# The seam between the expert slots and the last stage: slots 23 to 29 written out under nested conditions, three products ahead of the last expert output, and the last 512 tokens stored in input order by SyncE

### What is the reference?

```python
def _moe_ref(x, modality_id, w_gate, modality_bias, w1, w2):   # N, D, E, F = 3072, 384, 8, 1024
    logits = x @ w_gate + modality_bias[modality_id]
    e_idx = np.argmax(logits, axis=1)
    ...
    for e in range(E):
        mask = e_idx == e
        ...
        h = np.maximum(x[mask] @ w1[e], 0.0)
        out[mask] = gate_w[mask, None] * (h @ w2[e])
    return out

def _moe2_ref(x, w1, w2, w3, w_out):                            # 384 -> 768 -> 384
    h = np.maximum(np.maximum(x @ w1, x @ w2), x @ w3)
    return h @ w_out

def reference(**kwargs):
    attn_out = _attn_ref(...)          # linear attention with a decaying state, 4 x 8 heads, 768 x 48
    x = attn_out as 3072 rows of 384
    x = _moe_ref(x=x, ...)             # each row goes through one of 8 experts
    return _moe2_ref(x=x, ...)
```

### What does the change do?

Every engine but SyncE gets slots 23 to 29 as written-out code, each under a condition inside the one before, so the first false one leaves them all. TensorE loads its two table values before the slots, and runs `three(0, 0, 0)` between the transposes of the last slot and its expert output; the third product of `three(0, 1, 0)`, which writes the bank of the expert output, waits for its copy. Only the first 20 tiles (`FRONT`) are compacted in expert order; the last four take their rows in input order, with positions from `pos_i`, and SyncE stores them with a plain DMA. The early gathers of the last stage wait for four more slots.

```diff
+FRONT = NT - GRP
...
             n_last = eng.value_load(tab[0:1, T_MISC, 1:2], min_val=NT - 1, max_val=MAXSLOT - 1)
-            with eng.If(n_last > NT - 1):
-                body(NT - 1, (NT - 1) % 2, (NT - 1) // 2, None)
-            with eng.Fori(NT // 2, NSLOT // 2) as jj:
-                for par in range(2):
-                    j = jj * 2 + par
-                    with eng.If(j < n_last):
-                        body(j, par, jj, None)
+            with ExitStack() as inner:
+                for j in range(NT - 1, MAXSLOT - 1):
+                    inner.enter_context(eng.If(n_last > j))
+                    body(j, j % 2, j // 2, None)
             return n_last
...
+            for t in range(FRONT, NT):
+                sp.wait_ge(o_copied, t + 1)
+                sp.dma_start(out[t * P:(t + 1) * P, :], o_sb[:, t % 2, :]).then_inc(o_stored[t % 2], 16)
             for c in range(2):
-                sp.wait_ge(o_stored[c], 16 * NT // 2)
+                sp.wait_ge(o_scattered[c], 16 * FRONT // 2)
+                sp.wait_ge(o_stored[c], 16 * GRP // 2)
...
             def slots_before(t):
-                return t + 1 + E
+                return t + 1 + E + GRP
...
-                for q in range(GRP):
-                    store(g, q)
                 if more:
+                    for q in range(GRP):
+                        store(g, q)
                     low((g + 1) * KF2, 0)
...
+                    if tile_is_last(g) and q >= 2:
+                        act.wait_ge(o_stored[q % 2], 16)
+                    else:
+                        wait_from_first(act, o_scattered[q % 2], g * 32 + q // 2 * 16)
...
+            n_front = totp[:, src, PAD + FRONT - 1, :]
...
-            dve.tensor_copy(cnt[:, 0, 2, EPAD:EPAD + E], n_e)
-            dve.scalar_tensor_tensor(out=pad_of[:, :], in0=cnt[:, 0, 0, EPAD:EPAD + E], scalar=float(P), in1=n_e,
+            dve.tensor_copy(cnt[:, 0, 2, EPAD:EPAD + E], n_front)
+            dve.scalar_tensor_tensor(out=pad_of[:, :], in0=cnt[:, 0, 0, EPAD:EPAD + E], scalar=float(P), in1=n_front,
                                      op0=ALU.mult, op1=ALU.subtract)
...
+            dve.tensor_copy(row_i[:, FRONT:NT], pos_i[:, FRONT:NT])
...
-            n_last = slots(pe, slot)
-            n_experts = pe.value_load(turn_tab[0:1, E:E + 1], min_val=1, max_val=E)
-            spar_last = pe.value_load(tab[0:1, T_MISC, 4:5], min_val=0, max_val=1)
-            turn_hidden(n_last)
-            expert_out(n_last, n_experts * PIECES, spar_last)
-
-            def three(g, f, par):
+            def three(g, f, par, y_left=None):
...
                 for m in range(3):
+                    if m == 2 and y_left is not None:
+                        pe.wait_ge(ey_copied, y_left)
+                        pe.nop(nofuse=True)
                     products(ps[:, MB + 3 * (f % 2) + m, :],
...
+            n_experts = pe.value_load(turn_tab[0:1, E:E + 1], min_val=1, max_val=E)
+            spar_last = pe.value_load(tab[0:1, T_MISC, 4:5], min_val=0, max_val=1)
+            n_last = slots(pe, slot)
+            turn_hidden(n_last)
             pe.wait_ge(m_split, M_PIECES + 1)
             pe.wait_ge(xlo, n_last + 2)
             pe.nop(nofuse=True)
             three(0, 0, 0)
-            pe.wait_ge(ey_copied, n_last + 1)
-            pe.nop(nofuse=True)
+            expert_out(n_last, n_experts * PIECES, spar_last)
```

More of the change, by code:

```diff
@@ L341, in attention_moe_kernel @@
         o_copied = sem("o_copied")
+        o_scattered = [sem("o_scattered%d" % c) for c in range(2)]
         o_stored = [sem("o_stored%d" % c) for c in range(2)]
@@ L648, in store @@
                 if not (isinstance(g, int) and g == 0):
-                    pool.wait_ge(o_stored[q % 2], g * 32 + q // 2 * 16 - 16)
+                    pool.wait_ge(o_scattered[q % 2], g * 32 + q // 2 * 16 - 16)
                     pool.nop(nofuse=True)
@@ L658, in store @@
                     in_=o_sb[:, q % 2, :], in_offset=None
-                ).then_inc(o_stored[q % 2], 16)
+                ).then_inc(o_scattered[q % 2], 16)
             n_stored = [pool.value_load(tab[0:1, T_MISC, 2 + c:3 + c], min_val=(NT - 1) // 2, max_val=NSLOT // 2)
@@ L862, in _, with tile_is_last @@
             h2_hi(0, 0)
+            def tile_is_last(g):
+                return isinstance(g, int) and g == NG - 1
             def out_tiles(g):
@@ L867, in out_tiles @@
                     act.wait_ge(o_done, tile + 1)
-                    wait_from_first(act, o_stored[q % 2], g * 32 + q // 2 * 16)
+                    if tile_is_last(g) and q >= 2:
+                        act.wait_ge(o_stored[q % 2], 16)
+                    else:
+                        wait_from_first(act, o_scattered[q % 2], g * 32 + q // 2 * 16)
                     act.activation(o_sb[:, q % 2, :], ps[:, OB + q % 2, 0:DM], ACT.Copy).then_inc(o_copied, 1)
@@ L1180, in compact_rows @@
             def compact_rows():
[L1182 to L1187, removed]
+                reached = row_f[:, 0:FRONT, :]
+                link(dve.tensor_tensor(reached, c_of[:, 0:FRONT].unsqueeze(2).to_broadcast([P, FRONT, E]),
+                                       cend[:, :].unsqueeze(1).to_broadcast([P, FRONT, E]), ALU.is_ge))
+                link(dve.tensor_tensor(reached, reached, pad_of[:, :].unsqueeze(1).to_broadcast([P, FRONT, E]), ALU.mult))
+                link(dve.tensor_reduce(row_s[:, 0:FRONT], reached, AX_X, ALU.add))
+                dve.tensor_tensor(row_i[:, 0:FRONT], row_s[:, 0:FRONT], c_of[:, 0:FRONT], ALU.add).then_inc(rows_ready, 1)
             def slot(j, par, jj, piece):
@@ L1478, in _ @@
             three(0, 0, 0)
-            pe.wait_ge(ey_copied, n_last + 1)
-            pe.nop(nofuse=True)
+            expert_out(n_last, n_experts * PIECES, spar_last)
             def group(g, par, more):
                 for f in range(1, KF2):
-                    three(g, f, par)
+                    three(g, f, par, n_last + 1 if isinstance(g, int) and g == 0 and f == 1 else None)
                     if more and f <= GRP:
```

### What does the profiler show before the change?

One profiled execution on the slowest core, in us unless ns is written; L12 is line 12 of the kernel. 1 busy time (PEld: TensorE's weight loads), 2 busy tenths in 40 slices (PEclk: granted clock), 3 DMA queues, 4 the chain that ended last, 5 costly groups with the idle time before them and its releaser, 6 DMA issues.

```text
span 749.3 us, 14984 instructions
## 1 busy us (share of the span) xinstructions
PE 673.0 (90%) x4632; PEld 586.1 (78%) x4633; DVE 294.2 (39%) x556; ACT 238.9 (32%) x525; POOL 288.2 (38%) x401
## 2 busy tenths in 40 slices
PE   1879999019999999999999799999999999999994
PEld 1758887017999999899999688988988988889883
DVE  7888997976333333633332123122032022131110
ACT  2746774305233333533332122122121121221210
POOL 8775781624222222233244043233233342342322
PEclk9989999558999999999999799999999999999998
DMA  7997992526222222623221001011010110101001
GB/s 179 259 263 215 296 287 111 180 77 204 70 64 63 63 63 63 209 64 85 65 64 54 13 11 32 28 37 32 33 33 22 42 32 11 47 26 32 22 0 43
DMA packets 31410, 65.44 MB, mean 87 GB/s; under 512 B 8544, under 2 KB 19936, under 8 KB 31360
## 3 DMA queue, kind: packets, MB, share of 16 engines
q1 hardware_dynamic: 16896, 36.04, 16.8%
q0 software_dynamic: 5824, 15.37, 6.9%
q10 hardware_dynamic: 8640, 13.40, 5.5%
HBM read 48.64 MB, written 16.15 MB: 86 GB/s over the span
## 4 chain that ended last, share of the span: by engine, by line
PE 83%; DVE 6%; DMA 3%; issue 3%; POOL 3%; ACT 0%; ACTq 0%; DVEq 0%; POOLq 0%
PE ps L1380 68%; PE ps L1266 3%; PE ps L1408 3%; PE ps L1296 3%; DMA x_rows<-y_sb 3%; PE ps L1306 1%; PE ps L1371 1%; PE ps L1291 1%; PE ps L1427 1%; PE ps L1276 1%; PE ps L1326 1%; PE ps L1313 1%; DVE aT L938 1%; DVE totp L1044 1%; POOL rkT L506 0%
## 5 line engine op out<-in xcount | busy, mean ns | idle before, releaser
L1226 DVE TENSOR_TENSOR max<-ps,max 128x512 f32<-128x512 f32 x36 | 24.9, 692 | 179.1 <-PE ps L1380 179.1
L675 POOL TENSOR_TENSOR h2l<-max,h2h 128x512 fp32r<-128x512 f32 x36 | 46.6, 1294 | 104.0 <-ACT h2h L856 103.9
L1380 PE MATMUL ps<-w2h,hTh 128*128 x208 | 71.4, 343 | 2.9 <-DVE hTl L1170 2.9
L1380 PE MATMUL ps<-w2h,hTl 128*128 x208 | 71.0, 341 | 0.0
L1380 PE MATMUL ps<-w2l,hTh 128*128 x208 | 70.8, 340 | 0.0
L799 ACT ACTIVATE hTh<-ps 128x512 fp32r<-128x512 f32 x52 | 28.3, 596 | 124.7 <-PE ps L1408 78.0
L1380 PE MATMUL ps<-w1h,xTh 128*128 (+1 forms) x156 | 64.9, 416 | 2.6 <-ACT xTh L756 2.4
L1380 PE MATMUL ps<-y0h,minw_hi 128*128 128x512 f32 x162 | 65.0, 401 | 0.0
L1380 PE MATMUL ps<-y0h,minw_lo 128*128 128x512 f32 x162 | 64.2, 396 | 0.0
L1380 PE MATMUL ps<-y1h,minw_hi 128*128 128x512 f32 x162 | 63.9, 394 | 0.0
L1380 PE MATMUL ps<-y0l,minw_hi 128*128 128x512 f32 x162 | 63.3, 391 | 0.0
(11 more groups left out here) (216 smaller groups left out, 1404.9 us busy)
## 6 DMA issues: line engine op xcount, KB each, us to landing
rkv_sb<-in_rkv SPq DMA_DIRECT2D x24, 576.0 KB, 6.4
rkT<-in_rk_turned SPq DMA_DIRECT2D x48, 192.0 KB, 4.5
y_rows<-y_sb ACTq DMA_DIRECT2D x25, 192.5 KB, 2.5
x_rows<-y_sb ACTq DMA_DIRECT2D x24, 192.0 KB, 5.2
stage<-in_w SPq DMA_DIRECT2D x9, 512.0 KB, 4.2
stage<-in_w SPq DMA_DIRECT2D x6, 576.0 KB, 4.0
m_raw<-in_m_in ACTq DMA_DIRECT2D x9, 384.0 KB, 3.6
y_rows<-masks SPq DMA_DIRECT2D x8, 192.5 KB, 4.7
```

The lines of the kernel that those rows point to most:

```text
L675: pool.tensor_tensor(h2l[:, f, :], max2[:, f % 2, :], h2h[:, f, :].bitcast(F32), ALU.subtract).then_inc(h2lo, 1)
L1226: dve.tensor_tensor(max1[:, f % 2, :], ps[:, MB + 3 * (f % 2) + 1, :], max0[:, f % 2, :], ALU.max).then_inc(m1_done, 1)
L1380: last = pe.matmul(out_ap, a(k), b(k), start=(k == 0 and n == 0), stop=(k == chunks - 1 and n == 2))
```

### How fast was the old version?

| what | us |
|---|---|
| median of 3 (lowest, highest) | 748.55 (747.82, 749.18) |
| the profiled execution | 751.15 |
| its span | 749.3 |
| TensorE busy in the span | 673.0 (90%) |
| VectorE, ScalarE, GpSimd busy | 294.2, 238.9, 288.2 |
| mean granted TensorE clock | 0.954 |

### What happened to the run time?

Run time went down by 2.4%.

The changed kernel takes 732.29 us (median of 4 runs, 731.50 to 732.87), the kernel before 748.87 us in the same comparison: a ratio of 0.9764, with a 95% interval of 0.9735 to 0.9793, or 16.6 us less. The prediction said 742.9 us with a range of 738.5 to 747.0. It had the direction, and the gain is nearly three times the 5.7 us that it named.

What follows compares the result with a forecast made beforehand. The prediction took TensorE to bound the kernel where the change acts, with a seam costing about 9 us. It summed 748.6 - 4.8 (seam) - 0.9 (end store) = 742.9 us, range 738.5 to 747.0.

Steps and rivals of the forecast that it cites:

- The end: After the last copy: a plain store by SyncE drops most of GpSimd's 0.78 us start and 0.99 us issue, 0.9 us off.
- TensorE's wait of 2.86 us for the low halves of h: Before the last expert output: 27 third-stage products (6.3 us) cover splits of 1.08 and 1.29 us, so the wait goes for certain.
- The pause at the loop's exit: After slot 24: under 1 us left brings back nearly all 9 us (739 us); about 2 us left, 3 to 4 us.
- the case chosen: At the seam: a case between under 1 us and about 2 us of pause left, taken as 4.8 us off.
- The clock: TensorE at the seam: holds if under 1 us of pause stays, falls for some microseconds if about 2 us stays.
- The other way out that it named: Far jump misses on all engines, TensorE stands 6 us or more, GpSimd's gathers stop it again: 750 us; slower 0.04.

### Why the prediction had the direction and missed the size

The main cause of the outcome is two separate gains of the same size: 8.3 us at the seam between the expert slots and the last stage, and 8.2 us at the very end, where GpSimd's closing DRAIN no longer stands behind the last store. The seam, measured over the same work, went from 36.26 to 27.96 us, and the time from the last output copy to the end from 10.5 to 2.3 us. With the order and the stores of the last four tiles put back alone the kernel took 741.04 us against 732.29; its seam was still 27.96 us, and the time from the last copy to the end was 10.6 us again.

**The end: this is the step that failed.** The prediction took the end for the latency of a store. GpSimd begins its indirect store 0.78 us after the copy and spends 0.99 us on it, a plain store by SyncE drops most of that, so 0.9 us come off. The gain was 8.2 us, so 7.3 us of the miss lie here. The trace of the kernel before had the hint. The last indirect store began at 739.55 and landed 2.6 us later; the span ended at 749.3, and nothing in the sum stood for the 7 us between. The chain of waits stopped at that store too and left them unnamed. They were a DRAIN of GpSimd's queue, 9.55 us from 739.6 on. It isn't a matter of the store: with all stores as in the changed kernel and one memset of 0.10 us by GpSimd behind the last copy, the kernel took 738.85 us, and the DRAIN (8.36 us from 728.1) ended the span. What the change brought is that GpSimd has no work in the last 13 us, so its DRAIN is over, at 725.5 us, before the last copy begins. The Trainium skill, "VectorE: DVE Perf Modes", section "The DRAIN you can't avoid", gives about 12 ns, on all five engines, for the DRAINs that the runtime adds before and after a kernel. The closing DRAINs here stand on a line of the kernel itself and are not of one size: 7 ns for SyncE, 0.52 us for ScalarE, 0.70 us for VectorE, 3.31 us for TensorE, 8.36 to 9.55 us for GpSimd.

**TensorE's wait of 2.86 us for the low halves of h: right that 27 products cover it, with a part left out.** The prediction put the first products of the last stage over this wait and counted under them only ScalarE's and VectorE's splits. ScalarE also has to leave its own slots first, which took it 3.1 us before. The low halves were ready at 421.87 us and the first product of the last expert output started at 423.81, so all of it fitted, with 1.9 us to spare. Uncovered, the wait would have been longer than before: with TensorE's old order at the seam put back alone it was 4.60 us, since the shorter exit brings TensorE there 2.4 us sooner and ScalarE only 0.7, and the kernel took 742.24 us. The reordering and the shorter exit need each other. From the 36.26 us of before, the new exit alone took off 1.1 us, the new order alone 4.9 us, both 8.3 us.

**The pause at the loop's exit: the mechanism was right, the case chosen was not.** The prediction said that the jump over five slots may have to fetch its code, that with under 1 us left nearly all of some 9 us come back, with about 2 us only 3 to 4, and it took 4.8 us as a case between. The pause was 0.68 us, and 8.3 us came back; 3.5 us of the miss lie here. The jump did stall: TensorE's sequencer, which reads the program and hands the products on, spent 3.59 us in that one branch. The Trainium skill, "Runtime: NRT & Kernel Launch", section "Instruction fetch mechanics", says that a taken branch out of the two pages held makes the engine wait for a fetch; the trace agrees with that as far as a branch of 3.59 us can, where the short ones of the loop took 0.22. What the prediction left out is that the sequencer runs ahead. It reached the branch at 412.7 us, 3.2 us before TensorE ran dry at 415.95, so most of the stall was hidden.

**The two table loads were the part of the exit that counted.** TensorE reads two values of a table into registers, and in the kernel before it did so behind the slots, 1.3 us of the sequencer (from 419.3 to 420.6). With the whole old exit put back, loop and loads, the seam took 3.4 us more than in the changed kernel (736.59 us in all). With the loop and its seven false conditions put back and the loads left ahead, the pause was 1.18 us, the clock held, and the seam took 0.5 us more (733.02 us). So, with the loads ahead, written-out slots give 0.5 us, and the loads give the other 2.9, part of it by keeping the clock up.

**The clock: the prediction was right that a pause of about 2 us brings it down, and too dear on what follows.** With the whole old exit under the new order, TensorE paused 2.48 us and its clock was at 0.50 in the 2 us after 420. The granted clock rose again 3.4 us after the fall, and slow work cost 1.6 us. In the kernel before it stayed low for about 10 us, from 421 to 431; there the pause of 2.49 us was followed by the wait of 2.86 us while the clock was low. With the old exit under the new order about 5 us of the seam came back, where 3 to 4 had been named.

Together: 7.3 us at the end and 3.5 us at the seam make 10.8 us, and the prediction was 742.9 - 732.3 = 10.6 us too high. The other way out that it named was that the far jump stalls all engines, TensorE stands for 6 us or more, and GpSimd's gathers, with less room, stop it again. The far jump did hold TensorE's sequencer (3.59 us) and ScalarE (2.7 us), but TensorE stood only 0.68 us, and from the seam to the last copy it took 293.24 us, as before (293.25).

### What carries over to other kernels?

Look at what closes the program before costing its last store: compare the end of the last piece in the chain of waits with the end of the span, and look at the closing instructions of each engine. If GpSimd's last work is within about 8 us of the end, its DRAIN is on the path, and giving that last work to another engine pays many times the work's own duration.

At a seam between two stages, put independent products of the next stage in front of those that wait for other engines, and take register loads out of the way between them. A control stall counts only beyond what the sequencer has already handed on, here 3.2 us. Count the slow work that follows a pause too: beside the standing still, it was 1.6 us after a pause of 2.48 us, 2.6 us after one of 4.60 us, and 3.6 us in the kernel before, where two pauses (2.49 and 2.86 us) came in a row. These are estimates: what the seam took beyond the changed kernel's 27.96 us, less the longer pauses.

### What did the runs show of the hardware that was not expected?

- GpSimd's closing DRAIN ends 8.3 to 8.6 us after its last instruction, be that an indirect DMA, a subtraction of 1.28 us (the last indirect DMA 32 us back) or a memset of 0.10 us (some 40 us back). Why it takes that long isn't shown; a kernel whose GpSimd uses no DMA at all wasn't run.
- One forward branch over five written-out slots held TensorE's sequencer 3.59 us and kept ScalarE's next instruction back 2.7 us, against 0.22 us for a short branch of TensorE and 0.05 us for one of ScalarE. Most of it passed unseen on TensorE because it came 3.2 us early. What the time in the branch went into isn't shown.
- The clock of TensorE held over pauses of 0.65, 0.68 and 1.18 us. It fell within pauses of 2.48 and 4.60 us, and 0.3 us after the end of the one of 2.49 us in the kernel before (at 421.3).
